# Attention and two expert layers on one core: a third set of scores and a new order of the opening

**Trace summary.** How to read it: one execution, slowest core, us unless ns; L and a number is a source line. 1 busy time by engine, 2 the same in 40 slices (tenths; PEclk the granted TensorE clock), 3 DMA queues, 4 the chain that set the end, 5 groups by cost and what they waited for, 6 DMA issues and landing times.

```text
span 922.4 us, 15625 instructions
## 1 busy us (share of the span) xinstructions
PE 916.1 (99%) x5964; PEld 845.9 (92%) x5964; DVE 426.1 (46%) x905; ACT 373.1 (40%) x1003; POOL 457.6 (50%) x444
## 2 busy tenths in 40 slices
PE   8999999999999999999999999999999999999998
PEld 8999999999999999999999988888888888888897
DVE  5677447557466474564646542242224223222232
ACT  5666443544445435345356532242224223322332
POOL 7788368788687596785742232222222222222122
PEclk9999999999999999999999999999999999999999
DMA  6665462542523424323044420020002000200100
GB/s 187 185 185 156 98 151 63 127 116 65 134 62 73 128 72 107 93 63 81 1 141 154 132 83 1 1 92 1 0 1 91 0 0 0 68 0 0 46 1 23
DMA packets 87170, 68.75 MB, mean 75 GB/s; under 512 B 38720, under 2 KB 73024, under 8 KB 87104
## 3 DMA queue, kind: packets, MB, share of 16 engines
q1 hardware_dynamic: 86944, 67.71, 26.6%
q10 hardware_dynamic: 160, 0.15, 0.0%
HBM read 52.76 MB, written 15.08 MB: 74 GB/s over the span
## 4 chain that ended last, share of the span: by engine, by line
PE 99%; DVE 0%; ACT 0%; issue 0%; DVEq 0%
PE pY L836 22%; PE pH L900 21%; PE pY L915 21%; PE pH L831 21%; PE pS L647 4%; PE pS L650 2%; PE pO L717 1%; PE pH L798 1%; PE pY L859 1%; PE pO L673 1%; PE pO L747 1%; PE pY L688 0%; PE pO L697 0%; PE pO L688 0%; PE pO L669 0%; PE pO L693 0%
## 5 line engine op out<-in xcount | busy, mean ns | idle before, releaser
L337 POOL TENSOR_TENSOR g_hl<-act,g_hl 128x288 fp32r<-128x288 f32 (+2 forms) x208 | 199.0, 957 | 436.4 <-ACT g_hl L941 436.4
L836 PE MATMUL pY<-g_hl,w_out_hl 128*128 128x288 f32 x1536 | 234.6, 297 | 0.0
L831 PE MATMUL pH<-x_hl,w_in_hl 128*128 128x288 f32 x1428 | 213.2, 296 | 0.0
L836 PEld LDWEIGHTS pY<-g_hl,w_out_hl 128*128 128x128 f32 x1536 | 211.3, 188 | 0.9
L900 PE MATMUL pH<-x_hl,w_in_hl 128*128 128x512 f32 (+1 forms) x960 | 208.6, 368 | 0.0
L915 PE MATMUL pY<-w_out_hl,g_hl 128*128 128x512 f32 x864 | 207.8, 390 | 0.0
L900 PEld LDWEIGHTS pH<-x_hl,w_in_hl 128*128 128x128 f32 x960 | 169.0, 188 | 31.0
L831 PEld LDWEIGHTS pH<-x_hl,w_in_hl 128*128 128x128 f32 x1428 | 196.3, 188 | 0.2 <-DVE act L1284 0.2
L915 PEld LDWEIGHTS pY<-w_out_hl,g_hl 128*128 128x128 f32 x864 | 161.2, 188 | 33.0 <-POOL g_hl L337 0.3
L941 ACT ACTIVATE g_hl<-act 128x288 fp32r<-128x288 f32 (+2 forms) x208 | 103.8, 500 | 194.2 <-DVE act L1518 103.9
L1516 DVE TENSOR_TENSOR act<-act 128x512 f32<-128x512 f32 (+1 forms) x80 | 55.5, 693 | 270.9 <-ACT act L1190 270.9
(11 more groups left out here) (146 smaller groups left out, 761.8 us busy)
## 6 DMA issues: line engine op xcount, KB each, us to landing
qk_f<-qk SPq DMA_DIRECT2D x32, 292.0 KB, 3.2
vd_f<-vp SPq DMA_DIRECT2D x64, 144.0 KB
stage_in<-w_in SPq DMA_DIRECT2D x32, 256.0 KB, 2.8
stage_out<-w_out SPq DMA_DIRECT2D x32, 256.0 KB, 2.9
v_loc<-vp SPq DMA_DIRECT2D x24, 240.0 KB, 4.7
score_bands<-act SPq DMA_DIRECT2D x48, 114.8 KB, 2.4
x_scratch<-y_sb SPq DMA_DIRECT2D x8, 576.0 KB, 4.1
out<-o_sb SPq DMA_DIRECT2D x18, 256.0 KB, 2.1
```

Source lines behind the costliest of these rows:

```text
L337: eng.tensor_tensor(lo, full, hi.bitcast(F32), ALU.subtract).then_inc(signal, 1)
L831: last = pe.matmul(pH[:, f % 2, 0:T1], w_in[:, wp, c, f * P:(f + 1) * P], x1[:, par, mp, c, :], start=c + n == 0, stop=c == C - 1 and n == 2)
L836: last = pe.matmul(pY[:, c, 0:T1], w_out[:, wp, f, c * P:(c + 1) * P], g_hl[:, f % RING, mp, 0:T1], start=f + n == 0, stop=f == NF - 1 and ...
```

**Old kernel.**

- median of 3 runs: 924.42 us
- the profiled execution's own time: 924.15 us
- its span in the profile: 922.4 us
- TensorE matmuls busy: 916.1 us (99%)
- VectorE, ScalarE, GpSimd busy: 426.1, 373.1, 457.6 us
- DMA: 68.75 MB, mean 75 GB/s
- chain that ended last: TensorE 99%

**Reference program.**

```python
# q, k, v: (B=4, H=8, S=576, D=64); q and k are drawn 8 times larger than v
def _attn_ref(q, k, v):
    factor = 4
    scale = 1.0 / np.sqrt(D)
    q_d = q.reshape(B, H, S // 4, 4, D).mean(axis=3)      # k_d, v_d likewise
    out_up = np.repeat(sm_attn(q_d, k_d, v_d), 4, axis=2) # softmax attention on means of 4
    mask = np.abs(pos[:, None] - pos[None, :]) < factor   # local attention, 7 keys for each row
    scores = np.where(mask, scale * q @ k.T, -1e9)
    out_local = softmax(scores) @ v
    return out_up + out_local

x = attn_out as (2304, 512)
h = x @ w_in;  x = (h * sigmoid(h)) @ w_out                # w_in (512, 2048), w_out (2048, 512)
h = x @ w2_in; r = maximum(h, 0); out = (s * r * r + b) @ w2_out
```

**Change tried.**

`keep_warm` is called with 0 instead of 3 in both places inside the loop over the units of the opening; the 14 at the start and the 11 in the first softmax stay. A third set of scores (bank `pY[:, 1]`, own statistics) joins the two; the sets of what follows the scores stay two. The scores of unit 2 follow the transposes of unit 0, those of unit 3 follow the sums of unit 0, and then those of unit u + 3 follow the transposes of unit u. ScalarE and VectorE move the rounding of x one slot later, and ScalarE moves its weight piece behind the exponentials. `SUMS_ORDER` and the order of the loads are new, with a weight's two matrices loaded apart. The local values `v_f` come in two transfers of 76.5 KB for a pair, one for a head, instead of three of 51 KB. In tile 1's last slot GpSimd waits once for x's sums ahead of its four subtractions, each of which still waits for its own high part.

```diff
--- before.py
+++ after.py
@@ -111,11 +111,12 @@
 
 
 
-WARM_START, WARM_COPIES, WARM_FIRST_SOFTMAX, WARM_SOFTMAX = 14, 3, 11, 3
-
-
-SUMS_ORDER = [("v", 0), ("qk", 1), ("v", 1), ("fill", 0), ("qk", 2), ("fill", 1), ("v", 2), ("fill", 2), ("qk", 3),
-              ("fill", 3), ("v", 3), ("fill", 4), ("qk", 4), ("fill", 5), ("v", 4), ("fill", 6), ("fill", 7)]
+WARM_START, WARM_COPIES, WARM_FIRST_SOFTMAX, WARM_SOFTMAX = 14, 0, 11, 0
+
+
+SUMS_ORDER = [("v", 0), ("qk", 1), ("qk", 2), ("v", 1), ("fill", 0), ("fill", 1), ("qk", 3), ("v", 2),
+              ("fill", 2), ("qk", 4), ("v", 3), ("fill", 3), ("fill", 4), ("fill", 5), ("fill", 6), ("v", 4),
+              ("fill", 7)]
 
 
 EARLY_UPS = 2
@@ -228,10 +229,13 @@
             at[0] += columns
             return ring[0:partitions, at[0] - columns:at[0]]
 
-        st_odd = piece(TQ, 16)
-        works = [Work(pS, pO, prob[:], prob_d[:], pT[:], pdT[:, :, 0, :], st[:], o_down[:]),
-                 Work(pY[:, 2], pY[:, 3], piece(TQ, NJ * KW).rearrange("p (j k) -> p j k", k=KW), piece(DQ, SD),
-                      piece(KW, HALF), piece(KC, 2 * DQ).rearrange("p (c q) -> p c q", c=2), st_odd, piece(P, DQ))]
+        st_odd, st_third = piece(TQ, 16), piece(TQ, 16)
+        score_sets = [(pS, st[:]), (pY[:, 2], st_odd), (pY[:, 1], st_third)]
+        out_sets = [(pO, prob[:], prob_d[:], pT[:], pdT[:, :, 0, :], o_down[:]),
+                    (pY[:, 3], piece(TQ, NJ * KW).rearrange("p (j k) -> p j k", k=KW), piece(DQ, SD),
+                     piece(KW, HALF), piece(KC, 2 * DQ).rearrange("p (c q) -> p c q", c=2), piece(P, DQ))]
+        works = [Work(scores, *outs[:5], stats, outs[5]) for n in range(6)
+                 for scores, stats in [score_sets[n % 3]] for outs in [out_sets[n % 2]]]
 
         act1 = ring[:, 0:RING * T1].rearrange("p (r t) -> p r t", t=T1)
         at = [RING * T1]
@@ -254,7 +258,7 @@
 
         def work(n):
 
-            return works[n % 2 if startup(n) else 0]
+            return works[n % 6 if startup(n) else 0]
 
 
         qk_loaded = [sem("qk_loaded_0"), sem("qk_loaded_1")]
@@ -454,10 +458,11 @@
                         return
                     if not (isinstance(half, int) and n < 4):
                         sp.wait_ge(attended, n - 2)
-                    for j in range(NJ):
-                        r0 = par * HALF + j * TQ + 1
-                        sp.dma_start(v_f[:, buf, j], vp[batch, u:u + 2, r0:r0 + KW, :].rearrange(
-                            "h k d -> k h d")).then_inc(v_loaded[buf], 16)
+                    for r in range(2):
+                        first = vp[batch, u + r, par * HALF + 1, :]
+                        sp.dma_start(v_f[:, buf, :, r, :], bass.AP(
+                            tensor=first.tensor, offset=first.offset,
+                            ap=[[D, KW], [TQ * D, NJ], [1, D]])).then_inc(v_loaded[buf], 16)
 
                 def load_in(layer, f):
                     n = layer * NF + f
@@ -552,20 +557,26 @@
                 sp.wait_ge(q_cleared, 4)
                 load_v(unit(first, 0), keys=False)
                 load_qk(unit(first, 2))
+                load_in(0, 0)
                 load_v(unit(first, 0), sums=False)
-                load_in(0, 0)
+                load_qk(unit(first, 4))
                 load_v(unit(first, 2), keys=False)
+                load_in(0, 1)
                 load_out(0, 0)
-                load_qk(unit(first, 4))
                 load_v(unit(first, 2), sums=False)
-                load_weights(0, 1)
-                load_v(unit(first, 4))
                 load_qk(unit(first, 6))
-                load_weights(0, 2)
-                load_v(unit(first, 6))
+                load_v(unit(first, 4), keys=False)
+                load_v(unit(first, 4), sums=False)
+                load_out(0, 1)
+                load_in(0, 2)
                 load_qk(unit(first, 8))
-                load_weights(0, 3)
-                load_v(unit(first, 8))
+                load_v(unit(first, 6), keys=False)
+                load_out(0, 2)
+                load_v(unit(first, 6), sums=False)
+                load_in(0, 3)
+                load_v(unit(first, 8), sums=False)
+                load_v(unit(first, 8), keys=False)
+                load_out(0, 3)
                 load_qk(unit(first, 10))
                 sp.dma_start(sb_col[:, 0:1], s2).then_inc(sb_loaded, 16)
                 sp.dma_start(sb_col[:, 1:2], b2).then_inc(sb_loaded, 16)
@@ -632,11 +643,13 @@
                         if n == 0:
                             pe.wait_ge(q_cleared, 2)
                             pe.wait_ge(qk_loaded[0], 48)
-                            pe.wait_ge(maxima_cleared, 2)
+                            pe.wait_ge(maxima_cleared, 3)
                         if not masked_by_pe(n):
                             pe.wait_ge(probs_ready, n)
-                        elif n >= 2:
+                        elif n == H:
                             pe.wait_ge(probs_ready, n - 1)
+                        elif n >= 3:
+                            pe.wait_ge(probs_ready, n - 2)
                         if masked_by_pe(n):
                             pe.matmul(work(n).s_loc, ident_r[:], mask[:, par:par + NJ, :], start=True, stop=False,
                                       skip_group_check=True)
@@ -683,7 +696,7 @@
                     if k == 0:
                         pe.wait_ge(pT_copied, n + 1)
                         pe.wait_ge(vd_summed, m + 1)
-                        pe.wait_ge(v_loaded[buf], 16 * NJ * (half * (H // 4) + u // 4 + 1))
+                        pe.wait_ge(v_loaded[buf], 32 * (half * (H // 4) + u // 4 + 1))
                     if k < 2 and startup(n):
                         pe.matmul(o.outs[:, 0:HALF].rearrange("p (a r) -> p a r", r=POOL),
                                   vd_s[:, buf, k].rearrange("p h d -> p (h d)"),
@@ -868,8 +881,12 @@
                 keep_warm(WARM_FIRST_SOFTMAX)
                 for u in range(H):
                     trans_unit(unit(first, u))
-                    if u + 2 <= H:
-                        score_unit(unit(first, u + 2))
+                    if u == 0:
+                        score_unit(unit(first, 2))
+                    elif u + 3 < H:
+                        score_unit(unit(first, u + 3))
+                    elif u == H - 2:
+                        score_unit(unit(first, H))
 
                     c = u - H + C - 1
                     if c < 0:
@@ -879,6 +896,8 @@
                         for f in range(EARLY_UPS):
                             up1(0, 0, f, c, fill=True)
                     attend_unit(unit(first, u))
+                    if u == 0:
+                        score_unit(unit(first, 3))
                     if u < H - 1:
                         keep_warm(WARM_SOFTMAX)
                 trans_unit(unit(first, H))
@@ -1051,13 +1070,14 @@
                 def first_slot(u):
 
                     h = (0, 0, 0)
-                    if w := unit(h, u):
-                        pT_copy(w)
-                        (fill_in, fill_out)[u % 2](0, u // 2)
+                    if 0 <= u < H:
+                        pT_copy(unit(h, u))
+                    if 0 <= u - 1 < H:
+                        evacuate(unit(h, u - 1))
                     if u + 2 <= H:
                         exps(unit(h, u + 2))
-                    if w:
-                        evacuate(w)
+                    if 0 <= u < H:
+                        (fill_in, fill_out)[u % 2](0, u // 2)
 
                 def fill_both(layer, f):
                     if f < NF:
@@ -1165,7 +1185,7 @@
                 for r in range(2):
                     sc.dma_start(qk_f[r * D:(r + 1) * D, 0, r * HALF:(r + 1) * HALF],
                                  qk[0, 0, r, :, 0:HALF]).then_inc(qk_loaded[0], 16)
-                for u in range(-2, H):
+                for u in range(-2, H + 1):
                     first_slot(u)
                 tile0((1, 1, 0))
                 for t in range(1, N1 - 1):
@@ -1240,6 +1260,8 @@
                         ve.wait_ge(inverted, n + 1)
                         ve.tensor_scalar(o.prob_d, o.s_dwn, rcp, 1.0 / POOL, ALU.mult, ALU.mult).then_inc(probs_ready, 1)
                         return
+                    if startup(n) and n >= 2:
+                        ve.wait_ge(transposed, n - 1)
                     ve.tensor_scalar(o.padded, o.total, 1e-9, None, ALU.add).then_inc(summed, 1)
                     ve.wait_ge(summed, n + 1)
                     ve.reciprocal(o.rcp, o.padded).then_inc(inverted, 1)
@@ -1324,10 +1346,10 @@
                     h = (0, 0, 0)
                     if u + 2 <= H:
                         maxima(unit(h, u + 2))
-                    if w := unit(h, u + 1):
-                        normalise(w)
-                    if w := unit(h, u):
-                        evacuate(w)
+                    if 0 <= u + 1 <= H:
+                        normalise(unit(h, u + 1))
+                    if 0 <= u - 1 < H:
```

(5 more changed lines are left out.)

**Predicted.** The prediction took TensorE to bound the kernel, in the opening and later: 924.4 - 5.9 (fillers) + 1.0 (ScalarE) + 0.6 (waits) = 920.1 us, 8 in 10 between 918.5 and 922.8.

**Outcome.** Run time stayed within half a per cent, down by 0.2%.

The changed kernel takes 921.82 us (median of 22 runs, 920.79 to 925.82) against 924.34 us (22 runs, 924.01 to 925.68) for the kernel before. The medians are 2.5 us apart. The ratio is 0.998 with a 95% interval of 0.9973 to 0.9988, which is 1.1 to 2.5 us; it weighs all runs, and the mean of the 22 runs is 922.6 us. The profiled execution took 921.95 us with a span of 920.0 us, so 2.4 us of span are gained. The time lies in the forecast range, but the gain is 0.6 of the 4.3 us that were forecast by the medians and less than half of it by the ratio (1.85 us).

What follows compares the result with a forecast made beforehand.

Steps and rivals of the forecast that it cites:

- TensorE sets the pace, and what the opening gives up reaches the end: Opening's first 41 us and after: TensorE limits, busy 719.2 of 722 us from 200 us on, so the gain lasts.
- Fillers worth 5.9 us: Opening, units 0 to 4 after scores and 0 to 6 after local sums: 5 x 0.49 + 7 x 0.49 us off TensorE.
- ScalarE would become the limit and take back 1.0 us: Opening, units 0 to 4: ScalarE, about 3.0 us a unit with its waits, takes back 0.2 us in each.
- 0.6 us of waits, with the v of pair 3 as the tight load: Opening: pair 3's v ready near 27.5 us, needed by unit 6 near 29; loads may land late, 0.6 us of waits.
- The third set of scores hides the softmax: Opening: TensorE goes on while the softmax two units back is finished, so latency is hidden; no separate size.
- GpSimd's one wait moves nothing on TensorE: GpSimd's one wait for x's sums: no effect on TensorE, so no term in the sum.
- The two transfers of the local values in place of three: Loads of the local values: two transfers replacing three move nothing on TensorE, so no term in the sum.
- The slow rate of TensorE coming back in the new waits: Opening's units: 0.27 us a matmul instead of 0.16, 8 x 1 us or more lost, 926 us; slower given 0.05.

**Why the prediction had the direction right and the size wrong.**

The main cause: the 36 filler matmuls were TensorE's own time, and with them out TensorE passes through the opening faster. With the fillers put back into the changed kernel it took 924.21 us, what the kernel before takes (924.34). The change gained 2.5 us by the medians and 1.85 by the ratio where 4.3 were forecast. The forecast took 5.9 us off for the fillers and gave back 1.0 for ScalarE and 0.6 for waits. In the traces 5.0 us came off, ScalarE took nothing back, the waits of the opening took 1.7 us, and 0.7 us was given back later. The errors in the fillers (0.9) and in ScalarE (1.0) nearly cancel, which is luck; the steps that made the gain too large are the wait of 0.6 us, which was 1.7, and the assumption that all of the opening's gain reaches the end.

**TensorE sets the pace, and what the opening gives up reaches the end: right in the main, not in full.** In the traces the lead over the kernel before is 3.08 us when tile 0 begins and 2.35 us at the end. Of the difference 0.2 us goes in tile 0 (why stays open), 0.4 us is won at the start of tile 2, and 0.9 us is lost inside it, where TensorE waits for a softmax held up by a band store that took 4.74 us to land. That loss varies from one execution to the next: it was 0.3 us in another trace of the same kernel, 0.9 with the scores of unit 6 moved (the same store took 4.36 us there), and nothing without GpSimd's one wait for x's sums and nothing with seven fillers added (no such store over 3.8 us). The kernel before with only its fillers out lost 0.8 us in tile 2 as well, at another place. The step "everything later is TensorE, so the gain reaches the end" read a 99% busy engine as having no other limit close behind; in tile 2 the transfers were.

**Fillers worth 5.9 us: mis-sized.** Each group of three was counted from its first row to the next group's, 0.49 us. But a matmul group's row begins while the group before it is still streaming. The right distance leaves out the row of the fillers. These are the rows of the kernel before ahead of the two groups:

```profile
15.29 0.41 PE L650 MATMUL pY<-d_f 128*72 128x144 f32 x2
...
16.90 0.80 PE L703 MATMUL pY<-act,v_f 102*128 102x96 f32 x6
```

From the last scores (15.29) to the sums (15.93) is 0.64 us, and in the changed kernel 0.24 (15.42 to 15.66), so the group held 0.40 us. From the local sums (16.90) to the transposes (17.97) is 1.07, and in the changed kernel 0.64 (16.64 to 17.28), so 0.43 us. 5 x 0.40 + 7 x 0.43 = 5.0 us were removed, 0.9 less than counted. The Trainium skill, "TensorE: Matmul & The Clock Gate", section "Wait — 56ns, not 53.3ns?", puts back-to-back matmuls at their columns over 2.4 GHz plus about 2.5 ns; the estimate for 288 columns is 0.12 us, 0.37 for three. The 0.40 and 0.43 us of the traces are near it, the 0.49 us of the prediction is not.

**ScalarE would become the limit and take back 1.0 us: wrong.** ScalarE keeps up, at 8.62 of 10 us busy, but with little to spare: over the three units of that stretch this is an estimated 2.9 us a unit, and the long wait in unit 3 gave it time, so whether it would keep up without that wait isn't shown. Units take 2.93 us without fillers where the prediction had 2.78 of useful work and a pace of about 3.0. The 0.15 us are not ScalarE's lag but the 0.09 and 0.05 us of scores and sums that had been counted to the fillers.

**0.6 us of waits, with the v of pair 3 as the tight load: the wrong load, and too small by 1.1 us.** The v was in time. The q and k of pair 3 were not: with scores taken three units ahead but only two buffers for q and k, that load can't start before unit 3's scores end at 14.5 us, it landed at 19.7, its sums are ready at 21.76, and TensorE wanted them at 20.55. Unit 3 took 4.21 us instead of 2.93, 1.28 us lost. Seven fillers set into the wait did not lengthen the opening, which shows that TensorE had the time to spare. Moving the scores of unit 6 behind the sums of unit 3 recovered only 0.3 us, because ScalarE's copy of the transposes then came up as a wait of 0.72 us. No run had a third buffer for q and k. Another 0.40 us went before unit 7's transposes, which wait for VectorE's low part of unit 5's x, now one slot later. Together the waits are 1.7 us, and 5.0 - 1.28 - 0.40 = 3.3 us, against 3.08 seen; 0.2 us is not assigned.

**The third set of scores hides the softmax: right, but its share isn't measured.** In the changed kernel no transposes after unit 0's wait for probabilities. With the fillers out of the kernel before and nothing else, the transposes of units 1 to 5 waited 0.43 us each, these units took 3.6 to 3.9 us, and the time was 923.28 us, 1.2 us less than the 924.47 of the kernel before beside it, against 2.5 us for the whole change. With fillers, the third set and the new order gained nothing measurable, and no run parts the two.

**GpSimd's one wait moves nothing on TensorE: wrong by 0.4 us, in the kernel's favour.** Without that wait GpSimd subtracts while VectorE adds, the four additions take 2.18 us and TensorE waits 0.59 us for the rounded x. With it they take 1.56 us and TensorE's wait is gone. The time without it, 921.40 us, is not told apart from the changed kernel's. The two transfers of the local values in place of three, which were also to move nothing, were not tried alone.

**The slow rate of TensorE coming back in the new waits: named as the way to the slower side; a lower clock did show in some runs.** Five of the 22 runs had a mean granted clock of 0.996 and took about 925 us. At half speed, 0.4% of 923 us lost is 7.4 us spent at 1.2 instead of 2.4 GHz, 3.7 us longer, which is the distance between the two levels of the runs, about 921.5 and 925 us. In the mean over the runs that costs 5 x 3.7 / 22 = 0.8 us. None of the 45 runs of the kernel before that were taken beside the experiments had less than 0.999, nor did the changed kernel with its fillers back fall below 0.998, while the kernel before with only its fillers out had two of ten runs at 0.996. Twelve more runs of the changed kernel had one, at 0.989 and 930.9 us, and three variants of it (without GpSimd's one wait, with the scores of unit 6 moved, with seven fillers in the wait) had none in 22 runs together. So the slower runs fit the mechanism, and are rarer than the 926 us case supposed; that the new waits cause them isn't shown. The Trainium skill, "TensorE: Matmul & The Clock Gate", section "What's actually happening", says that the throttled state is the default and activity lifts it. The traces agree in that the 14 fillers behind the idle start took 3.73 us, 0.27 each, and later ones 0.16. No trace caught one of the slower runs, so where in the kernel the clock falls isn't shown.

**What to carry to other kernels.**

The price of a group in a pipelined queue is the distance between its neighbours with it, less the same distance without it; its own rows start too early. When work is moved further ahead, count the input buffers as well as the output ones: three sets of scores over two buffers of q and k made a load the new limit. Filler matmuls can stand in waits that exist anyway: seven of them in the wait for that load, 1.03 us, made the opening no longer.

**What was not expected of the hardware.**

VectorE and GpSimd slowed each other here, where both work on operands in SBUF: a VectorE addition of 128x288 took 0.45 us alone and up to 1.07 us beside GpSimd's subtractions, and a subtraction took 0.80 us alone and up to 1.01 us beside the additions. These are the two tile views of VectorE's additions (shortest, median and longest in ns), the kernel before first:

```profile
L1399 DVE TENSOR_TENSOR x_rows<-x_rows,g_gap x4: 451/455/1074, 171.4 to 172.5; 128x288 f32<-128x288 f32 x4
```

```profile
L1421 DVE TENSOR_TENSOR x_rows<-x_rows,g_gap x4: 449/450/459, 168.6 to 169.7; 128x288 f32<-128x288 f32 x4
```

The Trainium skill, "SBUF — State Buffer", section "Who interferes with whom", says that a VectorE instruction with two SBUF inputs contends with a GpSimd instruction that reads SBUF. The traces agree: both additions' inputs lie in SBUF, and the one wait that keeps the two apart was worth 0.4 us on TensorE in all traces that had it.

The same kernel also had 920.7, 925 and once 930.9 us in it (mean clock 1.000, 0.996, 0.989), where the kernel before stayed within 923.9 and 925.7, and the changed kernel with its fillers back had one run of ten at 926.2 (0.998).
